# Attention, dense mixture and routed mixture: the squares of the raw decays are added on GpSimd from the ninth piece on

### What is the reference?

```python
mag = np.sqrt(a_re * a_re + a_im * a_im)
scale = np.minimum(mag, 0.999) / (mag + 1e-06)
a_re_n, a_im_n = (a_re * scale, a_im * scale)
for t in range(S):
    ar, ai = (a_re_n[:, :, t, :, None], a_im_n[:, :, t, :, None])
    new_re = ar * S_re - ai * S_im
    new_im = ar * S_im + ai * S_re
    kv = np.einsum('bhd,bhe->bhde', k[:, :, t], v[:, :, t])
    S_re, S_im = (new_re + kv, new_im)
    y[:, :, t] = np.einsum('bhd,bhde->bhe', q[:, :, t], S_re)
```

### Which lines change?

For the pieces 8 to 23, GpSimd waits for both squares and adds them; VectorE's add in the loop over the units is gone. The sums of pieces 0 to 7 stay on VectorE. The semaphore that ScalarE's root waits for is the same, raised now by GpSimd.

```diff
@@ block.gpsimd
                 nc.gpsimd.memset(pre[:, par, LEFT, RE, :, 0:1], 1.0).then_inc(zone_set, 1)
                 nc.gpsimd.memset(pre[:, par, LEFT, IM, :, 0:1], 0.0).then_inc(zone_set, 1)
+            for p in range(NCH + 2, UNITS):
+                n = span(p).stop - span(p).start
+                pool.wait_ge(squared, 2 * p + 2)
+                nc.gpsimd.tensor_tensor(mags[:, p % 2, 0:n, :], mags[:, p % 2, 0:n, :], scls[:, p % 2, 0:n, :],
+                                        ALU.add).then_inc(mag2_ready, 1)
@@ block.vector, loop over the units
                 product(p, 1)
-                if p + 1 < UNITS:
-                    add_squares_of_a(p + 1)
                 sums(p, 1)
```

### What does the profiler show before the change?

How to read it: one execution, slowest core, us unless ns; L and a number is a source line. 1 busy time by engine, 2 the same in 40 slices (tenths; PEclk the granted TensorE clock), 3 DMA queues, 4 the chain that set the end, 5 groups by cost and what they waited for, 6 DMA issues and landing times. The chain is left out here.

```text
span 2466.4 us, 40372 instructions
## 1 busy us (share of the span) xinstructions
PE 2248.1 (91%) x13726; PEld 2161.7 (88%) x13727; DVE 1105.8 (45%) x2266; ACT 764.2 (31%) x1362; POOL 185.3 (8%) x176
## 2 busy tenths in 40 slices
PE   0387988899999999999999999999999999499998
PEld 0265767899999999999999999999999999378897
DVE  6799997644433333333333333333333322554432
ACT  5688885411122111121211212112211122344432
POOL 0000000001011010110110101101001000022221
PEclk9988778899999999999999999999999999699999
DMA  3022211100000000000000000000000011334210
GB/s 130 33 69 79 83 55 57 38 26 26 0 26 26 0 26 0 26 26 0 26 0 26 26 0 26 26 0 26 0 26 26 0 46 39 131 136 143 84 40 20
DMA packets 44716, 96.79 MB, mean 39 GB/s; under 512 B 4101, under 2 KB 26651, under 8 KB 44640
## 3 DMA queue, kind: packets, MB, share of 16 engines
q1 hardware_dynamic: 40672, 84.97, 10.0%
q0 software_dynamic: 3968, 10.82, 1.3%
HBM read 161.83 MB, written 10.81 MB: 70 GB/s over the span
## 5 line engine op out<-in xcount | busy, mean ns | idle before, releaser
L1073 PE MATMUL bank<-x_parts,w_hi 128*128 (+1 forms) x3072 | 783.6, 335 | 0.8 <-DVEq L984 0.8
L953 ACT ACTIVATE h_hi<-bank 128x384 fp32r<-128x384 f32 x512 | 250.0, 491 | 1245.1 <-PE bank L1073 1245.0
L1073 PEld LDWEIGHTS bank<-x_parts,w_hi 128*128 128x128 f32 x3072 | 554.1, 188 | 1.1 <-DVEq L984 0.9
L1025 DVE SCALAR_TENSOR_TENSOR h_lo<-bank,h_hi 128x384 fp32r<-128x384 f32 x512 | 283.9, 557 | 571.9 <-ACT h_hi L953 571.9
L1073 PE MATMUL bank<-x_parts,w_lo 128*128 (+1 forms) x1536 | 513.8, 335 | 0.0
L1087 PE MATMUL bank<-w_hi,h_hi 128*128 128x384 f32 x1536 | 513.3, 334 | 0.0
L1087 PE MATMUL bank<-w_hi,h_lo 128*128 128x384 f32 x1536 | 513.1, 334 | 0.0
L1087 PE MATMUL bank<-w_lo,h_hi 128*128 128x384 f32 x1536 | 513.0, 334 | 0.0
L1045 DVE SCALAR_TENSOR_TENSOR mixed<-bank,gate,mixed 128x384 f32 (+1 forms) x336 | 207.5, 618 | 442.5 <-PE bank L1087 442.5
L1073 PEld LDWEIGHTS bank<-x_parts,w_lo 128*128 128x128 f32 x1536 | 288.9, 188 | 0.0
L1087 PEld LDWEIGHTS bank<-w_hi,h_hi 128*128 128x128 f32 x1536 | 288.3, 188 | 0.0
(11 more groups left out here) (203 smaller groups left out, 1896.1 us busy)
## 6 DMA issues: line engine op xcount, KB each, us to landing
routed_w_raw<-in_moe_w SPq DMA_DIRECT2D x64, 1536.0 KB, 6.7
w_raw<-in_moe_w SPq DMA_DIRECT2D x32, 768.0 KB, 6.0
q_k<-in_qk SPq DMA_DIRECT2D x24, 512.0 KB, 3.6
nus_normalised_and_decay<-in_a SPq DMA_DIRECT2D x20, 528.0 KB, 4.9
v_rows<-in_v SPq DMA_DIRECT2D x24, 192.0 KB, 2.3
mixed_rows<-mixed SPq DMA_DIRECT2D x4, 1152.0 KB, 4.6
nus_normalised_and_decay<-in_a SPq DMA_DIRECT2D x4, 432.0 KB, 4.5
routed_x<-mixed_rows,gather_now POOLq DMA_INDIRECT x31, 3.2
```

The costliest lines, as they stand in the source:

```text
L953: nc.scalar.activation(h_parts[par][0][:, c, :], h_bank[c], ACT.Relu).then_inc(h_hi, 1)
L1025: nc.vector.scalar_tensor_tensor(out=h_parts[par][1][:, c, :], in0=h_bank[c], scalar=0.0, in1=h_parts[par][0][:, c, :].bitcast(F32), op0=A ...
L1073: last = nc.tensor.matmul(h_bank[c].rearrange("p (u s) -> p u s", u=SUB), w1_parts[half][w][:, k, c * PT:(c + 1) * PT], mem.x[:, bass.ds(b ...
```

### What were the times without the change?

| what | before |
|---|---|
| profiled execution | 2468.14 us, span 2466.4 us |
| PE busy over the span | 2248.1 us (91%) |
| DVE (VectorE) busy over the span | 1105.8 us (45%) |
| ACT (ScalarE) busy over the span | 764.2 us (31%) |
| POOL (GpSimd) busy over the span | 185.3 us (8%) |
| 200 to 250 us: DVE, ACT, PE, POOL busy | 48.89, 42.88, 36.39, 0.00 us of 50 |
| 300 to 350 us: DVE, ACT, PE, POOL busy | 48.85, 42.72, 43.44, 0.00 us of 50 |
| 500 to 550 us: DVE, ACT, PE, POOL busy | 23.87, 7.53, 50.00, 0.00 us of 50 |
| VectorE's adds of the squares (L247) | 24, median 700 ns, first at 10.2 us, last at 359.4 us |

### What was expected?

VectorE's own instruction stream was taken to bound the attention; some 7.5 us given back against holding by GpSimd's adds left about 0.4 us lost per piece, 6 to 7 us slower: 2475 us, range 2459 to 2487.

### Faster or slower?

The kernel needs nearly the same time, 0.23% more.

The changed kernel took 2478.14 us (median of 16 runs, 2473.27 to 2481.76); the kernel before, run beside it, took 2471.56 us (16 runs, 2463.71 to 2477.21). The ratio is 1.0023, with a 95% interval of 1.0013 to 1.0032: slower by 3 to 8 us.

What follows compares the result with a forecast made beforehand.

Steps and rivals of the forecast that it cites:

- VectorE's own stream bounds the attention: Attention, about 140 to 375 us: VectorE's instruction stream is the bound, so time taken out moves the dense mixture's start and end.
- The removed adds give back 7.5 us: VectorE's stream, pieces 8 to 23: 16 removed adds give back 0.49 us each, somewhat less in three pieces, some 7.5 us.
- GpSimd's add takes 1.2 us and holds VectorE for up to that, perhaps less beside the two mask instructions, which read PSUM: GpSimd's add of 528: estimated 1.2 us; if exclusive with two-SBUF-operand instructions, VectorE loses 0.7 us per piece, beside masks nearer 0.3.
- The estimated loss of 0.4 us per piece after the gain: Each of 16 pieces: net loss taken as about 0.4 us, between 0.7 and 0.3, making the kernel 6 to 7 us slower.
- Together: Whole kernel: holding by GpSimd's adds against the adds given back, about 0.4 us per piece, 6 to 7 us slower.

### Why was the prediction right?

**The main cause.** GpSimd's add reads SBUF, and while it runs a VectorE instruction with two SBUF operands stands still. Beside each of the 16 moved adds one VectorE instruction was longer, by 0.78 to 1.15 us, 16.85 us in all, while VectorE had to give up only 16 adds worth 0.4 to 0.5 us of its stream each. With 16 such GpSimd adds put into the kernel before on a tile of their own, and VectorE's adds kept, the kernel took 1.0027 of the time of before; with memsets of 1.53 us in their place, which only write, 0.9999; with the add on neither engine, 0.9995. So the reading costs, and not GpSimd's activity, and ScalarE, which needs GpSimd's sums, never waits for GpSimd in the trace of the changed kernel. The Trainium skill ("SBUF — State Buffer", sections "SBUF: two separate sides" and "Who interferes with whom") states this rule: a VectorE instruction with two SBUF inputs contends with a GpSimd instruction that reads SBUF and not with one that only writes it, and whichever starts first has the port for the whole instruction. This case's traces agree on the first two points: 1.51 us instead of 0.36 beside an add, and 0.36 unchanged beside a memset. On the third they show both orders: beside a VectorE instruction that kept its 1.05 us, GpSimd's add took 2.22 us instead of 1.31; the two began within 3 ns of each other, so which was first can't be told from the trace.

**The forecast.** It was 6 to 7 us slower; measured was 6.6 us between the medians (2478.14 against 2471.56 us), 5.7 us by the ratio. Of its steps:

- *VectorE's own stream bounds the attention.* Only just. With the add on neither engine and two more instructions of 0.70 us left out of the stream for each of the 16 pieces, VectorE was busy for 15.8 us less than without the add alone, its waits from 115 to 385 us (for TensorE's scores and ScalarE's results) were 15.1 us longer, and the attention ended 0.6 us earlier. In the other direction those waits shrink: they were 12.1 us beside the GpSimd memsets and 6.8 us beside the GpSimd adds that nothing waits for. VectorE was held for 13.2 us there, and ScalarE's copy of y (the result of a unit, a chunk of 128 positions) in unit 16 came 8.0 us later: 13.2 less 5.3 is 7.9.
- *The removed adds give back 7.5 us.* This term was mis-sized as a part of the kernel's time. In VectorE's stream the 0.49 us per unit are there (product to sums 0.38 us now, 0.88 before). With the add on neither engine ScalarE's copy of y in unit 16 came 5.8 us earlier than in the trace with the memsets, at nearly the same clock of TensorE, but the kernel was only 0.0005 faster, about 1.2 us (interval: 4.0 us faster to 1.5 us slower). In that pair of traces the difference was lost in units 17 and 18, as told below.
- *GpSimd's add takes 1.2 us and holds VectorE for up to that, perhaps less beside the two mask instructions, which read PSUM.* The duration was 1.31 us, the holding 1.05 us on average (16.85 / 16). The masks relieved nothing: two adds began at the end of a mask, and the scan instructions right behind stood, sums of 1.20 instead of 0.20 us and a product of 1.48 instead of 0.36 us. The estimated loss of 0.4 us per piece after the gain was 0.6 us in the stream (16.85 - 7.5 = 9.4 us), and the kernel as a whole paid less than that.
- *Together.* The stream became 3 us longer than forecast, and the kernel paid some 3 us less than its stream. VectorE's waits can take up a part of the holding, as the 8.0 us for 13.2 show, and TensorE's clock adds to the time in units 17 and 18; how these make up the 3 us is not shown. The two errors cancelled; the direction was right for the stated reason, the nearness of the size is partly luck.

**What a pair of profiles shows too much.** The dense mixture began 14.1 us later in the profile after than in the profile before, and the span ended 11.1 us later (the parts behind the dense mixture took 2.9 us less, which is not explained), but the medians differ by 6.6 us. The profile before is not of a typical execution: it took 2468.14 us at a mean granted clock of TensorE of 0.960. Of 29 other executions of that kernel, 23 had a mean clock of 0.952 to 0.956 and a median of 2473.8 us, and 6 had 0.962 to 0.966 and a median of 2468.8 us. None of the 12 without any add was above 0.955; against the 23 alone, their median of 2471.44 us is 2.4 us faster.

By ScalarE's copy of y in unit 16 the lag was 9.8 us, close to the 9.4 us of the stream. Nearly 5 us more came in units 17 and 18, where no piece is left to scan, from TensorE's granted clock. Before, in the windows of 5 us (busy time and count of PE, PEld, DVE, ACT and POOL, then the granted clock, the DMA share and GB/s) it was back at 1.00 from 395 us on:

```profile
395.00:400.00 5.00, 5.00 (x35) 3.84 (x34) 4.90 (x7) 2.06 (x5) 0.00 (x0) 1.00 0.11 24
```

After, at the same work some 10 us later, it was 0.50, the 1.2 GHz level:

```profile
405.00:410.00 5.00, 5.00 (x25) 5.00 (x25) 4.93 (x6) 0.99 (x3) 0.00 (x0) 0.50 0.01 3
```

VectorE's next wait for the scores was 1.28 us before (402.18 us) and 6.16 us after (416.82 us). All seven traces, with VectorE's waits and TensorE's mean granted clock from 115 to 385 us, and the start of ScalarE's copy of y in unit 16 and the time from there to the copy in unit 17:

| kernel | waits, us | clock | copy of y, unit 16 | to unit 17 |
|---|---|---|---|---|
| before | 8.0 | 0.82 | 384.6 us | 13.8 us |
| before, with GpSimd memsets | 12.1 | 0.76 | 389.2 us | 13.6 us |
| before, with further GpSimd adds | 6.8 | 0.79 | 397.2 us | 13.6 us |
| changed | 6.8 | 0.81 | 394.4 us | 17.1 us |
| add on neither engine | 13.7 | 0.77 | 383.4 us | 17.1 us |
| changed, GpSimd's adds doubled | 5.1 | 0.79 | 405.2 us | 17.1 us |
| add on neither engine, two normalising steps left out | 28.8 | 0.76 | 382.8 us | 17.1 us |

The late return stands in all four traces without VectorE's add in the loop and in none of the three with it. That suits a cause in the change as well as chance; one trace of each kernel can't settle it. If it belongs to the change, a part of the 6.6 us is its price and not the holding's, and it would also be what ate the gain of the kernel with the add on neither engine. The kernel with further GpSimd adds and VectorE's add kept, whose trace lacks the late return, took 1.0027 of the time of before, so the holding's cost does not rest on it.

### What carries over to other kernels?

Work that reads SBUF, moved from VectorE to GpSimd, is not free where VectorE meanwhile runs instructions with two SBUF operands: here an elementwise add of 528 columns saved 0.49 us of VectorE's stream and held it for 1.00 to 1.15 us. Look at what stands in VectorE's stream at the moment when GpSimd will run, and look for the loss in longer VectorE instructions, since the waits for semaphores do not show it. And before a gain on the busiest engine is counted whole, look for the engine right behind it: 7.5 us taken out of VectorE's stream brought the kernel about 1.2 us (at most 4.0 by its interval), and 15.8 us more came back as 15.1 us of waits.

### What was not expected of the hardware?

The exclusion is not shown as idle time: VectorE counts as busy while it stands, so its busy time rose from 1105.8 to 1114.7 us with 16 instructions fewer.

TensorE had been idle for 5.0 us in unit 17, behind its scores, in both profiles and then ran at either level: matmul groups of the same shape (four of 128x48) took 0.57 us before and 0.98 us after, and unit 17 lasted 13.8 us before (384.6 to 398.4 us between ScalarE's copies of y) and 17.1 us after (394.4 to 411.5 us). Whether or not the change has a part in it, this pair of profiles differs by 3 to 5 us through this alone, nearly as much as the kernels' medians do. The cost of a change of this size is therefore read from medians of many runs, and from traces only unit by unit.
